# Pair stage of a fused attention, expert and gated kernel: high parts first, and fewer single fold parts

### What does this kernel compute?

```python
# attention with decay: B, H, S, D = 8, 8, 576, 64
scores = q @ k.T / 8;  ret = scores * Dmat          # Dmat = gamma ** (i - j), causal
x = (ret @ v).transpose(0, 2, 1, 3).reshape(4608, 512)
# soft mixture: phi 512 x 32 slots, 8 experts of 4 slots, F = 1024
logits = x @ phi
d = softmax(logits, axis=0);  slot_input = (d.T @ x).reshape(8, 4, 512)
slot_out[e] = relu(slot_input[e] @ w1[e]) @ w2[e]
x = softmax(logits, axis=1) @ slot_out              # c @ slot_out
# gated layer: w1, w2 512 x 1024, w3 1024 x 1024, w_out 1024 x 512
out = ((x @ w1) * (x @ w2)) @ w3 @ w_out
```

### Which lines change?

Three places of the order on TensorE and one on VectorE change; no operation is added or removed.

- After attention, the fold parts 4, 1, 1, 3, 1, 2 become 4, 2, 0, 4, 0, 2, twelve in all in both.
- The transposes of slot_sb 0 come after unit 27 and its fold parts instead of after unit 25.
- In blocks 0 to 6 of the pair stage TensorE does the ten products with pair_hi first, waiting on high pieces alone, then the five with pair_lo, waiting on low pieces. Block 7 keeps three matmuls for each bank in turn.
- From block 2 on VectorE makes the next block's pair sum ahead of the low parts of this block.

```diff
             turn_softmax(GROUPS - 1)
-            fold(1)
+            fold(2)
             pe.wait_ge(slot_row3_ready, 1)
             mm(psum[0:96, STATE, 128:129], slot_row3[:, :, :]...).then_inc(common_spread, 1)
-            fold(1)
             dispatch(GROUPS - 1)
-            fold(3)
+            fold(4)
             pe.wait_ge(fold_total_ready, 1)
             mm(psum[:, STATE, 160:160 + SLOTS], ones[0:96, :], fold_total[:, :], ...).then_inc(total_spread, 1)
-            fold(1)
             pe.wait_ge(sum_added, GROUPS)
...
-                if u == 25:
+                if u == 27:
                     turn_slots(0)
...
-                for at, k in enumerate(range(5) if f < FT - 1 else ORDER):
-                    ...
-                    if at in (0, 2, 4):
-                        pe.wait_ge(pair_hi_ready, pieces)
-                        pe.wait_ge(pair_lo_ready, pieces)
-                    for n, (a, b) in enumerate(((pair_hi, w_hi), (pair_hi, w_lo), (pair_lo, w_hi))):
-                        last = mm(...)
+                if f < FT - 1:
+                    for k in range(5):
+                        if k in (0, 2, 4):
+                            pe.wait_ge(pair_hi_ready, pieces_of(k))
+                        if f == 0 and k >= 3:
+                            pe.wait_ge(c_t_ready, k - 2)
+                        for n in range(2):
+                            product(k, n)
+                    for k in range(5):
+                        if k in (0, 2, 4):
+                            pe.wait_ge(pair_lo_ready, pieces_of(k))
+                        last = product(k, 2)
+                else:
+                    pe.wait_ge(pair_hi_ready, pieces_before(f + 1))
+                    pe.wait_ge(pair_lo_ready, pieces_before(f + 1))
+                    for k in ORDER:
+                        for n in range(3):
+                            last = product(k, n)
...
                     pair_products(f + 1)
-                pair_lows(f, [1, 2] if f == 1 else None)
+                if f == 1:
+                    pair_lows(1, [1, 2])
                 if f < FT - 1:
                     dve.wait_ge(pair_lo_ready, pieces_before(f))
                     pair_sums(f + 1, 0, NFEAT, 4)
+                if f > 1:
+                    pair_lows(f)
```

More of the change, by code:

```diff
@@ L976, in _, with product, pieces_of @@
                 half, ff = divmod(f, 4)
-                for at, k in enumerate(range(5) if f < FT - 1 else ORDER):
[L978 to L981, removed]
-                    if at in (0, 2, 4):
-                        pe.wait_ge(pair_hi_ready, pieces)
-                        pe.wait_ge(pair_lo_ready, pieces)
-                    if f == 0 and k >= 3:
-                        pe.wait_ge(c_t_ready, k - 2)
-                    for n, (a, b) in enumerate(((pair_hi, w_hi), (pair_hi, w_lo), (pair_lo, w_hi))):
-                        last = mm(psum[:, bank, :], a[:, f % 2, P * k:P * (k + 1)], b[half][:, ff, :],
-                                  start=(f == 0 and n == 0), stop=(f == FT - 1 and n == 2))
-                    if f == FT - 1:
+                def product(k, n):
+                    x, y = ((pair_hi, w_hi), (pair_hi, w_lo), (pair_lo, w_hi))[n]
+                    return mm(psum[:, k if k < 4 else MISC, :], x[:, f % 2, P * k:P * (k + 1)], y[half][:, ff, :],
+                              start=(f == 0 and n == 0), stop=(f == FT - 1 and n == 2))
+                def pieces_of(k):
+                    if k == 4:
+                        return pieces_before(f + 1)
+                    return pieces_before(f) + (1 if f >= 2 or k < 2 else 2)
+                if f < FT - 1:
[16 more added lines that the diff above has]
+                            last = product(k, n)
                         last.then_inc(m_ready, 1)
```

### Where does the old version spend its time?

One profiled execution on the slowest core, in us unless ns is written; L12 is line 12 of the kernel. 1 busy time (PEld: TensorE's weight loads), 2 busy tenths in 40 slices (PEclk: granted clock), 3 DMA queues, 4 the chain that ended last, 5 costly groups with the idle time before them and its releaser, 6 DMA issues. The chain is left out here.

```text
span 392.3 us, 10241 instructions
## 1 busy us (share of the span) xinstructions
PE 370.0 (94%) x4215; PEld 275.2 (70%) x4215; DVE 161.2 (41%) x278; ACT 128.3 (33%) x249; POOL 163.0 (42%) x159
## 2 busy tenths in 40 slices
PE   3889999999989999899999999889999999999996
PEld 3878776768676768554656555468878888888885
DVE  1554465427544655161022000799753323233320
ACT  1122313211223123422343220622734444434442
POOL 1662242223232331554527450484955554554530
PEclk9999999989999999999999999999999999999999
DMA  8997999897989896869999990058226655556322
GB/s 270 397 358 263 402 383 341 269 379 275 401 300 383 319 394 235 312 262 353 367 415 410 423 417 36 2 115 219 67 94 232 224 192 186 191 179 232 117 107 107
DMA packets 37884, 104.25 MB, mean 266 GB/s; under 512 B 3988, under 2 KB 6484, under 8 KB 34004
## 3 DMA queue, kind: packets, MB, share of 16 engines
q1 hardware_dynamic: 37844, 103.66, 71.8%
HBM read 93.32 MB, written 10.32 MB: 264 GB/s over the span
## 5 line engine op out<-in xcount | busy, mean ns | idle before, releaser
L654 POOL TENSOR_TENSOR feat<-c_sb 128x512 f32<-128x512 f32 x45 | 56.4, 1265 | 47.8 <-PE psum L1024 44.3
L1233 DVE TENSOR_TENSOR weights_t<-psum,const_sb 128x512 f32<-128x512 f32 x72 | 46.3, 685 | 32.6 <-PE psum L689 32.6
L595 POOL TENSOR_TENSOR pkg_sb<-pkg_sb,const_sb 128x512 f32<-128x512 f32 x27 | 28.2, 1044 | 71.0 <-DMA pkg_sb<-in_tiles 71.0
L1024 PE MATMUL psum<-m_hi,feat_hi 128*128 128x512 f32 x144 | 56.1, 390 | 0.3 <-DVE m_lo L1452 0.3
L1024 PE MATMUL psum<-m_lo,feat_hi 128*128 128x512 f32 x144 | 56.0, 389 | 0.0
L1024 PE MATMUL psum<-m_hi,feat_lo 128*128 128x512 f32 x144 | 56.0, 389 | 0.0
L432 DVE TENSOR_TENSOR feat_lo<-feat,feat_hi 128x512 fp32r<-128x512 f32 x34 | 27.3, 802 | 62.1 <-ACT feat_hi L1169 60.9
L1169 ACT CAST feat_hi<-feat 128x512 fp32r<-128x512 f32 x45 | 27.9, 622 | 39.4 <-POOL feat L654 39.4
L628 POOL TENSOR_TENSOR w_lo<-fold_raw,w_hi 128x512 fp32r<-128x512 f32 x16 | 20.8, 1297 | 43.8 <-ACT wo_hi L1101 43.8
L1043 ACT COPY state_sb<-psum 128x256 f32<-128x256 f32 x32 | 11.9, 373 | 73.3 <-PE psum L738 73.3
L689 PE MATMUL psum<-pkg_sb 64*64 64x128 f32 (+1 forms) x864 | 28.1, 267 | 7.4 <-DMA pkg_sb<-in_tiles 6.1
(11 more groups left out here) (138 smaller groups left out, 569.4 us busy)
## 6 DMA issues: line engine op xcount, KB each, us to landing
pkg_sb<-in_tiles SPq DMA_DIRECT2D x59, 256.0 KB, 6.3
pkg_sb<-in_tiles SPq DMA_DIRECT2D x23, 512.0 KB, 6.9
c_sb<-c_rows SPq DMA_DIRECT2D x45, 256.0 KB
unit_a<-in_units SPq DMA_DIRECT2D x11, 1024.0 KB, 11.5
unit_x<-in_units SPq DMA_DIRECT2D x9, 1024.0 KB, 8.4
out<-out_sb SPq DMA_DIRECT2D x36, 256.0 KB, 2.1
fold_raw<-in_fold SPq DMA_DIRECT2D x12, 512.0 KB, 6.4
unit_a<-in_units SPq DMA_DIRECT2D x12, 512.0 KB, 8.0
```

Source lines behind the costliest of these rows:

```text
L595: nc.gpsimd.tensor_tensor(v_nat(g, t).rearrange("p (h d) -> p h d", h=HEADS), v_nat(g, t).rearrange("p (h d) -> p h d", h=HEADS), decay.un ...
L654: nc.gpsimd.tensor_tensor(feat[:, k, :], c_sb[:, s, x, :], c_sb[:, s, y, :], ALU.mult).then_inc(feat_ready, 1)
L1024: last = mm(psum[:, OUT + b, :], x, y, start=(at == 0 and m == 0), stop=(at == 4 and m == 2))
L1233: tt(weights_t[:, (2 * t + odd) % 4, :].rearrange("p (k b n) -> p k b n", k=2, b=2), psum[:, odd, :].rearrange("p (k b n) -> p k b n", k=2 ...
```

### What were the times without the change?

| what | value |
|---|---|
| time, median of 3 (lowest to highest) | 390.72 us (390.11 to 391.23) |
| profiled execution, its time / its span | 394.07 us / 392.3 us |
| TensorE (PE) busy | 370.0 us, 94% of the span |
| VectorE (DVE) / ScalarE (ACT) / GpSimd (POOL) busy | 161.2 / 128.3 / 163.0 us |
| mean granted TensorE clock | 0.994 of full speed |
| PE matmuls of the last stage, line 1024 | three groups of 144, 56 us each as modelled |
| first pair matmul starts / last ends in the span | 252.87 / 282.50 us |
| GpSimd starts the features of chunk 0 | 274.54 us |

### What did the forecast say?

TensorE, busy 94% of the span, was taken to bound both changed places. From 390.72 us, 0.8 (pair stage), 0.2 (after attention) and 0.1 (earlier features) were taken off, giving 389.6 us, range 388.9 to 390.6.

### Did it help?

Run time stayed within half a per cent, down by 0.45%.

| | before | after |
|---|---|---|
| time, median of 22 runs | 391.71 us | 389.86 us |
| ratio of the runs, after to before | | 0.9955, 95% interval 0.9933 to 0.9977 |
| profiled execution: time / span | 394.07 / 392.3 us | 393.09 / 391.3 us |
| first fold part starts | 162.89 us | 163.51 us |
| from there to the end of the span | 229.41 us | 227.79 us |

The kernel became faster by 0.45% (0.23 to 0.67%), that is 1.8 us (0.9 to 2.6). The ratio leaves out the two executions of the changed kernel that lie over 1.5% above its fastest; the medians are over all 22. The profiled pair shows only 1.0 us, since the profiled execution of the changed kernel spent 0.6 us more in attention, which the change does not touch. From the first fold part on, where the two kernels differ, 1.62 us are gone.

A forecast was written before the change was run, and what follows sets the result against it.

The forecast's parts named there:

- The last wait is block 2; it moves by 0.8 us, and earlier wins are swallowed.: Pair stage, block 2: with high products first, TensorE starts at about 260.9 instead of 261.69, 0.8 us; this wait swallows earlier wins.
- From there all blocks keep TensorE's pace; block 7's low parts move along with TensorE.: Pair stage after block 2: the 0.8 us stays to the end; what releases block 7's low parts moves with TensorE.
- 0.1 us for features that GpSimd can begin earlier.: GpSimd's features, begun near the end of the pair stage: an earlier begin gains 0.1 us.
- Two breaks less save 0.35 us, and a later last sum of VectorE takes back half: 0.2.: After attention: two fold breaks go, 0.35 us; VectorE's last sum moves from 173.49 to about 174.2; 0.2 us counted.
- The moved transposes count as nothing.: Transposes of slot_sb 0, moved behind unit 27 and its fold parts: counted as no change in time.
- The strongest way to no gain: GpSimd's features hold up the low parts of two blocks.: End of pair stage: another low-part delay like the 1.38 us one, ahead of block 7, returns the whole win, 390.8 us.

### Why was the prediction right in direction and range, and short by a third in its sum?

The forecast was 389.6 us, 1.1 us under the time before, as a sum of 0.8 us from the pair stage, 0.2 from the steps after attention, 0.1 from earlier features and nothing from the moved transposes. Measured were 389.86 us against 391.71, 1.8 us less (0.9 to 2.6). That the forecast time lies so near the measured one is luck: it started from 390.72 us, the median of three executions, and the median of 22 is 1.0 us higher, which nearly makes up for the gain that the sum lacks. From 391.71 the same sum would have given 390.6.

The main cause of the gain is the new order in the pair stage, TensorE's above all. Before, TensorE waited in blocks 0, 1 and 2 for VectorE's low parts (1.34, 0.49, 0.66 us); with the ten high products first it waits for ScalarE's high parts alone (0.85, 0.32, 0.37 us) and does the low products afterwards, without a wait of its own on them in those blocks. With the pair stage's part alone the trace from the first fold part to the end is 1.04 us shorter; with the rest alone 0.63; with all 1.62. Of the 1.01 us of the pair stage, 0.58 come with TensorE's order alone; the other 0.43 need VectorE's new order too, since with the old one they are lost ahead of block 7.

- **"The last wait is block 2; it moves by 0.8 us, and earlier wins are swallowed."** Right in the mechanism. Block 2 started 0.89 us earlier (260.80 instead of 261.69); the 0.48 us won at the first pair matmul is contained in it. The forecast took 0.14 us from the high part to the start; it was 0.05. That the high part sets it was tested: with the sum of block 2 ahead of block 1's low parts, the wait of 0.37 us was gone and block 2 started 0.37 us earlier.
- **"From there all blocks keep TensorE's pace; block 7's low parts move along with TensorE."** The first half is right. The second gave the right result for a reason that was incomplete, so by luck. These low parts do not only follow TensorE, they also depend on which GpSimd operation stands beside them. With the change they took 0.69 and 1.38 us, before 1.04 and 1.38, and the short wait ahead of block 7 went, 0.12 us of the pair stage; they ended 0.49 us before block 7 began. With VectorE's old order under TensorE's new one they took 1.34 and 1.37, and 0.43 us of the pair stage's 1.01 were lost at block 7. With GpSimd held back they took 0.69 and 0.28, and the wait was gone.
- **"0.1 us for features that GpSimd can begin earlier."** This gained nothing. GpSimd did begin earlier, at 273.12 instead of 274.54 us, and not earlier still, since it then waited for the load of c. But the wait within chunk 0 of the last stage stayed (0.26 before, 0.29 after), and so did the length of that stage (109.96 and 109.97 us). That the sum needed another 0.1 us is luck: it is the wait ahead of block 7.
- **"Two breaks less save 0.35 us, and a later last sum of VectorE takes back half: 0.2."** It was 0.27. The breaks gave what was forecast, 0.37 us by the starts of the fold parts, but 0.09 of it went at the step that spreads the totals, whose two matmuls took 0.24 us up to the slot step instead of 0.15. The late sum did not come: VectorE's scaling of group_sum started 0.7 us later and took 0.63 us instead of 1.33. In both kernels it ended 0.28 us behind the same GpSimd operation, as if it had to wait for it, and so at the same place.
- **"The moved transposes count as nothing."** This is the step that failed, a term put at nothing without a reason and the largest miss of the sum: they saved 0.35 us, a fifth of the gain. The four transposes between two expert units took 2.53 us from unit 24 to unit 26, against 1.74 us for the same units alone, 0.79 us. Between a fold part and a unit, where TensorE changes from one kind of matmul to the other anyhow, they added about 0.47 (0.80 us from the last fold matmul to the next unit, against 0.32 without them). With them between units 26 and 27, their copy long done, the 0.35 us were lost again, so it was not a wait for the copy. What makes the place between units dearer was not tested.
- **"The strongest way to no gain: GpSimd's features hold up the low parts of two blocks."** The mechanism is real and cost 0.43 us with VectorE's old order, less than the whole win that was feared. With the change, one low part of block 6 took 1.38 us beside the features (from 273.29), but it was not needed before 276.8, when TensorE came to the low products; only block 7, which needs all its low parts at the start, is exposed.

The Trainium skill, "SBUF — State Buffer", section "SBUF: two separate sides", says that VectorE and GpSimd share a pair of ports under an exclusive lock, held for a whole instruction, and that a VectorE operation with two SBUF inputs contends for it with a GpSimd operation that reads SBUF. The traces agree: pair_lo, with both inputs in SBUF, took 0.69 us alone and up to 1.34 beside a feature operation, and its end moved with GpSimd's, while the operation that makes m_lo from a PSUM input took 0.69 us beside GpSimd as well.

What stays open is small. The times resolve the whole gain but not its parts, so the split into 0.27, 0.35 and 1.0 us rests on the traces, in which a stage with the same code repeats within 0.04 us. Added up, the traces explain 1.62 of the 1.8 us, and the rest is within the interval. How long the first low part of block 7 takes is known from the profiled executions only: 0.69 us with the whole change and 0.80 with the pair stage changed alone, in both without a wait ahead of block 7.

### What carries over to other kernels?

Where a product is split into high and low parts made by different engines, order the matmuls by when their inputs come, not by output bank: here ten products that need only the high part covered 2.3 us in which the low part could arrive, worth 0.58 us by itself and 1.01 with VectorE's order. Then look for the block that still needs all inputs at its start, and for what runs beside them. A group of small transposes may cost less next to a place where TensorE changes its kind of matmul anyhow (0.35 us less here), and gains of tenths are found by lengths of stages from a common start, not by total times.

### What did the runs show of the hardware that was not expected?

- VectorE and GpSimd operations take turns as wholes. The same 128x128 subtraction took 0.28 us alone and 1.37 to 1.38 us beside GpSimd's feature products, and a feature product 1.04 us or up to 1.76. So a small shift in time changes an operation by a microsecond.
- Behind a wait TensorE does not restart at full pace: the second matmul starts 0.30 to 0.34 us after the first, against 0.23 in the steady run, so each wait costs about 0.1 us more than its idle time. A fold part behind another kind of matmul shows the same without a wait (167.70, then 168.03 us, before).
- Most of the scatter of the profiled executions lies in attention: the first fold part started between 158.98 and 166.12 us in eight of them, while the last stage took 109.93 to 109.97 us before, after and with the pair stage alone. Part of it goes with the clock. In three of the eight, among them those before and after, TensorE's granted clock fell once in attention, while it ran matmuls at 1.00, to 0.50 (the 1.2 GHz level) for some 3 us, and came back to 1.00. The executions with a mean granted clock below 0.998 have medians of 394.3 us (10 of 29 of the kernel before, run beside the experiments) and 392.1 us (7 of 22 of the changed kernel), the others 391.5 us (19) and 389.4 us (15), so the gain is there at either clock.
